# Moving the preparation of the next token group from tile 10 to tile 2 of the running group

**Profiler page.** The page is one execution under the profiler, slowest core; times in us unless marked ns, Lnnn a source line. Parts: engine busy times, 40 slices in busy tenths (PEclk is TensorE's granted clock), DMA queues, the critical chain, the costliest instruction groups (busy, mean ns, idle before and its releaser), DMA issues.

```text
span 1178.6 us, 18326 instructions
## 1 busy us (share of the span) xinstructions
PE 1169.5 (99%) x5184; PEld 902.1 (77%) x5184; DVE 793.8 (67%) x1276; ACT 890.5 (76%) x1652; POOL 812.5 (69%) x579
## 2 busy tenths in 40 slices
PE   8999999999999999999999999999999999999998
PEld 7777777777777777777777777777777777777776
DVE  6866766766666667667666666676676766766665
ACT  5977777877877878778778778787787787877875
POOL 7796687666786666876667866668766688666610
PEclk9999999999999999999999999999999999999999
DMA  8522122211222212222112222122221122221021
GB/s 174 63 50 55 31 58 58 53 38 32 51 58 53 57 30 33 58 58 53 37 26 57 58 53 49 35 36 58 58 53 37 26 58 58 53 49 34 16 50 18
DMA packets 276258, 58.43 MB, mean 50 GB/s; under 512 B 263568, under 2 KB 265616, under 8 KB 276112
## 3 DMA queue, kind: packets, MB, share of 16 engines
q1 hardware_dynamic: 269856, 57.31, 25.0%
q10 hardware_dynamic: 6384, 0.90, 0.6%
HBM read 24.62 MB, written 12.58 MB: 32 GB/s over the span
## 4 chain that ended last, share of the span: by engine, by line
PE 97%; DVE 1%; ACT 1%; DMA 0%; issue 0%; ACTq 0%; DVEq 0%
PE slot L966 42%; PE acc L1017 30%; PE acc L1005 21%; PE slot L987 4%; ACT half_relu L644 0%; DMA gen_in<-in_weight_gen 0%; ACT gate_high L655 0%; DVE taps_all L430 0%; DMA taps_all<-taps_all 0%; DVE taps_all L832 0%; DVE gate_low L787 0%; ACT square L650 0%; DVE conv L861 0%; DVE conv L430 0%; DVE slot L781 0%
## 5 line engine op out<-in xcount | busy, mean ns | idle before, releaser
L781 DVE SCALAR_TENSOR_TENSOR slot<-slot,square 128x512 f32<-128x512 f32 x512 | 357.9, 699 | 319.0 <-ACT square L650 319.0
L644 ACT ACTIVATE half_relu<-slot 128x512 f32<-128x512 f32 x512 | 302.8, 591 | 205.0 <-PE slot L987 178.9
L787 DVE TENSOR_TENSOR gate_low<-slot,gate_high 128x512 fp32r<-128x512 f32 x512 | 349.2, 682 | 16.5 <-ACT gate_high L655 13.6
L650 ACT ACTIVATE square<-half_relu 128x512 f32<-128x512 f32 x512 | 324.2, 633 | 16.4
L1017 PE MATMUL acc<-gate_high,out_w_main 128*128 128x512 f32 x1024 | 319.6, 393 | 0.0
L655 ACT ACTIVATE gate_high<-slot 128x512 fp32r<-128x512 f32 x512 | 298.7, 583 | 21.6 <-DVE slot L781 21.4
L430 POOL TENSOR_TENSOR taps_all<-x_in,tap_w 128x768 f32<-128x768 f32 x188 | 289.5, 1548 | 0.0
L1017 PEld LDWEIGHTS acc<-gate_high,out_w_main 128*128 128x128 f32 x1024 | 192.3, 188 | 69.4 <-DVE taps_all L837 0.3
L458 POOL TENSOR_TENSOR conv<-conv,taps_all 128x768 f32<-128x768 f32 x120 | 222.3, 1852 | 0.0
L1005 PE MATMUL acc<-gate_high,out_w_side 128*128 128x512 f32 x512 | 205.5, 401 | 0.4 <-DVE taps_all L832 0.4
L1005 PE MATMUL acc<-gate_low,out_w_side 128*64 128x512 f32 x512 | 203.3, 397 | 0.0
(11 more groups left out here) (83 smaller groups left out, 948.0 us busy)
## 6 DMA issues: line engine op xcount, KB each, us to landing
x_in<-in_x SPq DMA_DIRECT2D x122, 132.0 KB, 3.0
out<-taps_all SPq DMA_DIRECT2D x189, 64.0 KB, 1.8
xt_rest<-rest_turn SPq DMA_DIRECT2D x30, 256.0 KB, 2.5
xt_side<-rest_turn SPq DMA_DIRECT2D x60, 128.0 KB, 2.8
taps_all<-taps_all SPq DMA_DIRECT2D x32, 128.0 KB, 2.2
gen_in<-in_weight_gen SPq DMA_DIRECT2D x122, 28.0 KB, 2.0
out_raw<-in_moe_w_out SPq DMA_DIRECT2D x4, 384.0 KB, 5.7
in_side_low<-in_rest_low SPq DMA_DIRECT2D x2, 512.0 KB, 8.7
```

Of the source, the lines that this page charges most:

```text
L644: nc.scalar.activation(half_relu[n % 2][:], tile_slot(n)[:], ACT.Relu, scale=0.5, bias=0.5).then_inc(relu_done, 1)
L650: nc.scalar.activation(square[n % 2][:], half_relu[n % 2][:], ACT.Square).then_inc(square_done, 1)
L781: nc.vector.scalar_tensor_tensor(h[:], h[:], 1.0, square[n % 2][:], ALU.max, ALU.min).then_inc(gate_done, 1)
L787: nc.vector.tensor_tensor(gate_low[GATE_AT[n]][:], tile_slot(n)[:], gate_high[GATE_AT[n]][:].bitcast(F32), ALU.subtract).then_inc(gate_low ...
```

**Timings so far.**

| | before |
|---|---|
| median of 3 runs | 1180.43 us (1180.36 to 1180.43) |
| profiled execution | 1180.36 us, span 1178.6 us |
| PE busy | 1169.5 us (99%) |
| ACT busy | 890.5 us (76%) |
| POOL busy | 812.5 us (69%) |
| DVE busy | 793.8 us (67%) |
| granted TensorE clock, mean | 0.999 |

**Task.**

```python
def attn(x, weight_gen):
    w = np.exp(weight_gen - np.max(weight_gen, axis=-1, keepdims=True))
    w = w / (np.sum(w, axis=-1, keepdims=True) + 1e-09)
    x_pad = np.concatenate([zeros((B, K - 1, D)), x], axis=1)
    x_unf = x_pad[:, idx, :].reshape(B, S, K, H, group)
    return np.einsum('bshk,bskhg->bshg', w, x_unf).reshape(B, S, D)

def moe(x, w_in, w_out):
    h = x @ w_in
    g = np.where(h >= 1, h, np.where(h <= -1, 0.0, (h + 1) ** 2 / 4))
    return g @ w_out
```

**Patch.** In all pairs but the first, next_work is called at tile 2 in place of tile 10 on ScalarE and VectorE. On VectorE the two transposes of the finished output move into next_work: they now come behind the transpose of the new main input and the two softmax steps, and ahead of the transpose of the rest. In the last group, which has no next one, next_work still makes them. In the second group of pair 0 the maximum of a later group's softmax is taken after tile 2 in place of tile 5.

```diff
-FIRST_SOFTMAX_AFTER = ({13: ("max",), 15: ("sum", "inverse")}, {5: ("max",), 10: ("sum", "inverse")})
+FIRST_SOFTMAX_AFTER = ({13: ("max",), 15: ("sum", "inverse")}, {2: ("max",), 10: ("sum", "inverse")})
...
@@ ScalarE, body @@
                         elif n in SIDE_FIRSTS:
                             gate_top(*tile_before(pair, b, n))
-                            if n == SIDE_FIRSTS[1]:
+                            if n == SIDE_FIRSTS[0]:
                                 next_work(pair, b)
...
@@ VectorE, next_work @@
                 if not is_last(pair):
                     softmax(pair + 1, b, "sum")
                     softmax(pair + 1, b, "inverse")
+                turn_out_rest(*before(pair, b))
+                turn_out_main(*before(pair, b))
                 if has_next(pair, b):
                     turn_rest(*after(pair, b))
...
@@ VectorE, body @@
                             gate_rest(*tile_before(pair, b, n))
                             if n == SIDE_FIRSTS[0]:
-                                turn_out_rest(*before(pair, b))
-                                turn_out_main(*before(pair, b))
-                            else:
                                 next_work(pair, b)
                             gate(pair, b, n)
```

**Predicted.** TensorE, with 97% of the chain of waits, was taken as the bound. 1180.4 us plus one stand of 8.4 gave 1188.8; 1.2 for a lower clock or uneven refilling made 1190.0 us, range 1187.0 to 1193.5.

**After the run.** Slower: a run takes 0.97% more time than it did.

| | after | before |
|---|---|---|
| median | 1191.69 us (1190.62 to 1193.01, 4 runs) | 1180.39 us (1180.20 to 1180.43, 4 runs) |
| ratio | 1.0097, interval 1.0079 to 1.0114 | 1 |
| profiled execution | 1191.19 us, span 1189.4 us | 1180.36 us, span 1178.6 us |
| granted TensorE clock, mean | 0.995 | 0.999 |
| PE busy | 1172.5 us | 1169.5 us |

The kernel became slower by 11.3 us, about 1%. No instruction was added: the page counts 18326 in both.

What follows compares the result with a forecast made beforehand.

Steps and rivals of the forecast that it cites:

- The middle groups cost nothing.: Tile 2 of middle groups: output transposes slip by some tenths, with over 1 us before their products; cost nothing.
- The third group is the exception, because the convolution ends at 102.1 us and nothing hastens it.: Pair 1's first group, tile 2: ScalarE and VectorE, there by about 92, block until GpSimd's convolution ends at 102.12 us.
- TensorE's first output products come near 104.7 in place of 96.23: 8.4 us, once.: Pair 1's first group: output transposes queue behind the convolution wait, first accumulator free near 104.7; TensorE stands 8.4 us once.
- 1.2 us for a lower clock or uneven refilling.: After TensorE's stand in pair 1's first group: 1.2 us added, which no profile row sizes.
- In the next group GpSimd has caught up, no second stall.: Group after pair 1's first: GpSimd's cycle of some 28 us of 36 lets it catch up; no second stall.
- The emptied pause at tile 10 gives back 10.5 us.: Rival, side products: about 0.35 us wait removed in 30 groups, time near 1178.5; given little, 0.04 for faster.

**Why the prediction was right.**

The main cause of the 11.3 us is one late meeting. With the preparation of the next group moved from tile 10 to tile 2, ScalarE and VectorE ask in the third group (pair 1's first) for a convolution that GpSimd ends only at 102.0 us, 8 to 9 us after they are there. TensorE, which had been busy for 99% of the time, stands 7.0 us for the output transposes queued behind that wait. Behind that stand its clock is at the lower level for some 6 us, which costs 2.6 us more. With this one convolution cut short by 8 us, the kernel took 1182.4 us in place of 1191.7.

- **"The middle groups cost nothing."** Right, and exactly: 1060 us of them hold the same 4704 matmuls, shifted by 10.8 us. In the group at 600 us of the kernel before (611 after) the first output transpose starts 1.35 us ahead of the side products, where it was 1.39 before, and TensorE does not wait for it. GpSimd kept its reserve, as predicted: it waits 7.5 us a group at tile 2, where it waited 8.6 at tile 10.
- **"The third group is the exception, because the convolution ends at 102.1 us and nothing hastens it."** Right. It ended at 101.97 us. ScalarE and VectorE had been waiting since 93.1 and 93.95 us, and not since 92, which changes nothing, as the convolution sets the end.
- **"TensorE's first output products come near 104.7 in place of 96.23: 8.4 us, once."** Right in sum: they came at 104.48, 8.25 us later. Its path was partly another. The prediction said nothing of the third piece of the change, the maximum that is taken three tiles earlier in the second group. It waited 1.6 us for its transfer and cost TensorE 1.2 us at 60 us. That loss was then hidden in the great stand: TensorE came 1.2 us later to a meeting that GpSimd sets, and stood 7.0 us in place of 8.2. With the maximum put back, the stand was 8.2 us and the kernel took 1191.2 us, no better within its scatter. Where there was no great stand, it did cost: alone on the kernel before it made 1182.3 us of 1180.6. So the forecast did not suffer from the missing piece, and that was luck.
- **"1.2 us for a lower clock or uneven refilling."** This is the term that was mis-sized. The clock was at 1.2 GHz after the stand, for some 6 us more, and cost 2.6 us: with 29 products of filler in the stand it stayed at 2.4 GHz, and the delay through the stand was 7.02 in place of 9.59 us. The profile of the kernel before could not show it, since there the clock is at 1.00 from 20 to 1160 us. So 1180.4 + 8.25 + 2.6 = 1191.2 us, which is the profiled execution's time (1191.19). The median of the four other runs is 0.5 us higher; they have no profile, so what they lost more, and where, is not shown.
- **"In the next group GpSimd has caught up, no second stall."** Right. In the kernel changed only from pair 2 on, the stand came in the fifth group, just as long (7.04 us). The catching up is a debt of the move, paid once wherever it is made: the next convolution had been due eight tiles, some 18 us, later, and GpSimd's reserve was some 8 us a group.
- **"The emptied pause at tile 10 gives back 10.5 us."** This was the way to no slowdown, held unlikely, and it did not come. The waits of 0.35 us are all there: 21.1 us in total in both kernels, at 60 places, two in each group and not one. They are idle time of the weight loader ahead of the side products, whether the other engines have work in that pause or not. Nor would removing them have given 0.35 us each: the products there start 0.32 us apart in place of 0.23, so about 0.1 us of TensorE's time is at stake. That the switch from full products to pairs of half height makes this gap is likely from its place, and not tested. The sum was off as well: 1190.0 less 10.5 is 1179.5, and not 1178.5.

What stays open: how much better a gradual move (tile 6 in the third group, then tile 2) would do was not tried. Nor was it found why the early stand of about 2 us, at 58 to 61 us, brings the clock down in some runs only. Its length does not decide it. In the profiled runs the clock fell behind stands of 1.73 us (the move made one pair later), 1.90 (output transposes first), 1.92 (convolution cut short) and 2.17 (stand filled), and stayed at 1.00 behind 1.65 (the changed kernel) and 1.98 (the maximum alone).

**What to carry to other kernels.**

A change of order that is free in the steady state can cost once, where the pipeline passes from the old phase to the new one. So compute for the first iteration that asks earlier when its producer ends, and not only whether the producer's cycle (28 us) fits the period (36 us). A delay of one engine ahead of a place where it waits for a third engine is hidden by that wait, so the sum of all lost times is not the sum of all local waits. This holds only as long as the third engine is not delayed as well: with the output transposes first, the early slow clock made both TensorE and GpSimd 1.9 us later, and nothing of that was hidden. Where the bound engine is TensorE, add to a stand of several us the products behind it that start at half the rate.

**What the runs showed of the hardware that was not expected.**

- The clock behind a stand: after 7.0 us without work it stood at 0.50 until about 110 us, and 13 products started every 0.43 us in place of 0.23. It cost 2.6 us; with the stand filled the clock stayed at 1.00 and it cost nothing.
- A stand of about 2 us can do it too, but not always. With the maximum alone moved, six runs took about 1182.1 us at a mean clock of 0.999 to 1.0, and four about 1183.9 us at 0.997 to 0.998. The Trainium skill, in "TensorE: Matmul & The Clock Gate", section "What's actually happening", says that the clock gate falls to half rate after idling and that its observation runs free of the kernel's start, so that the moment of a transition varies. The runs agree as far as they go: the same code met both outcomes. Every kernel here that keeps the early stand of the maximum scatters by 1.5 to 2.4 us, the kernel before by 0.7 us over 19 runs. The early stand is not all of it, though: with the maximum put back, the changed kernel still scattered by 1.5 us over four runs.
- A low clock early on reaches other engines. In the kernel with the output transposes first, the slow stretch at 62 to 65 us held ScalarE back, GpSimd waited 1.29 us for its part at 76 us (it did not wait there in the changed kernel) and 0.5 us longer at the next step, and the convolution that sets the great stand ended at 103.8 us in place of 102.0.
